# State loaded by rows and turned with a permuted identity, the first x in halves, scores of batch 0 ahead of the second x

## Chip, cores and metric

One Trainium2 chip, one of its cores. The metric is the device time of one execution in microseconds (us). The engines are TensorE (PE; PEld for its weight loads), VectorE (DVE), ScalarE (ACT), GpSimd (POOL) and SyncE (SP), which here only issues transfers.

## What is computed

Three layers in a row, all in float32:

```python
# 1: attention between x (8 batches, 8 heads, 512 rows, 64) and state (8, 8, 32, 64)
scores  = x @ state.T / 8;   a  = softmax(scores)   # each x row over 32 state rows
xread   = a @ state
scores2 = state @ x.T / 8;   a2 = softmax(scores2)  # each state row over 512 x rows
sread   = a2 @ x
x = concat([xread, sread], rows)   # -> (4608, 512)
# 2: soft mixture of experts, phi (512, 32), w1 (8, 512, 1024), w2 (8, 1024, 512)
logits = x @ phi; d = softmax(logits, over rows); c = softmax(logits, over slots)
slot_out[e] = relu((d.T @ x)[e] @ w1[e]) @ w2[e];  x = c @ slot_out
# 3: top-1 mixture of experts, w1 (8, 512, 1024), w2 (8, 1024, 512)
e = argmax(x @ w_gate); out = prob[e] * sigmoid(x @ w_output_gate)[e] * relu(x @ w1[e]) @ w2[e]
```

## The kernel before

The five engines run programs written out by hand, which meet only at semaphores (`wait_ge`, `then_inc`). Each engine, and each engine's DMA queue, keeps its written order. So the order in the file is the order of the work.

**The attention stage** is a software pipeline of 11 steps k = 0 to 10 (`STEPS`, L608 on TensorE, L891 on ScalarE, L1065 on VectorE, L396 on GpSimd). In step k batch k is turned (`turn_x`, L517 to L525: its x, 128 rows by 512 columns four times, is transposed by TensorE in 16 transposes of 128x128, four to a PSUM bank, and copied to SBUF by ScalarE at L905), batch k-1 gets its scores (`scores`, L527 to L537: 16 matmuls), batch k-2 has its scores turned (`turn_scores`) and its slot reads made (`slot_reads`, L577 to L587), and batch k-3 has its weights and logits finished. ScalarE's exponentials of `scores2` are L927, its plain copies of the scores L931. VectorE takes the row maximum before them (L1093), and the softmax over 32 (L1072, L1076, L1103, L1105).

**How x comes in.** SyncE issues the eight loads of x (1 MB each, L299) into four buffers. Batches 0 to 3 are issued at once, batch 4 to 7 each when `slot_reads` of batch b-4 is done (L296 to L298). One engine then lays each batch from its buffer into `xr` (`lay_x`, L266 to L272), from where TensorE turns it: VectorE for batches 0 and 1 (L1056, L1063), GpSimd for the others (L398). There is one `xr`, so `lay_x` of batch b waits until batch b-1 is turned.

**The preamble** (L494 to L510 on TensorE, L880 to L889 on ScalarE) stands ahead of step 0. The state is loaded as `state_n` by eight DMAs of 64 KB, in pieces of one 64-element row (256 bytes): four issued by SyncE (L292), four by ScalarE (L881). phi comes behind SyncE's four (L293), then x. TensorE waits for all nine, makes eight 128x128 transposes (L499), and ScalarE scales them by 1/8 into `stateT` (L884). TensorE then multiplies every state head by its part of phi, in 128 matmuls of 64x32 by 32 columns (L506), which ScalarE copies into `pcat` (L888). Only then does step 0 begin. In step 1 TensorE turns batch 1 and then makes the scores of batch 0.

**Weights.** Behind the first four x, SyncE issues the two small gate loads (L312, L313) and the first of 24 weight loads of 2 MB (L307). Weight load 1, 2 and 3 stand behind the loads of x of batch 4, 5 and 6. Loads 4 to 7 wait for the attention's buffers to come free, load 8 for `u_psum` (L332), the first large product behind the attention, and the later ones for buffers that the layer-2 matmuls release (L722, L740, L770). `state_n` is read again at L683, some 80 us after the preamble.

Layer 3 ends the kernel: 35 tiles of 128 rows, with bf16 hidden matmuls (L847, L848) and float32 output matmuls (L859).

The functions touched by the change:

Of the kernel before, what the change touches and what calls it, by code (L numbers as in the profile page):

```python
# [22 lines left out]
ALU = mybir.AluOpType  # L23
# [3 lines left out]
P = 128  # L27
# [3 lines left out]
G = NH // 2  # L31
# [24 lines left out]
def build(nc, x, state, phi, w1, w2, wgate, wogate, v1, v2, out, table):  # L56
    with ExitStack() as ctx:
# [32 lines left out]
        stateT = z1[:, 1024:2048].rearrange("p (b c) -> p b c", b=NB)  # L90
        ewp = [z1[:, 2048 + EWW * i:2048 + EWW * (i + 1)].rearrange("p (r w) -> p r w", w=NS + 1) for i in range(2)]
# [10 lines left out]
        z2 = sb("z2", [P, NT * ROWW])  # L102
        sr = z2[:, 0:1024].rearrange("p (b c) -> p b c", b=NB)
# [66 lines left out]
        pE, pR, pT, pL = bank[4], bank[5], bank[6], bank[7]  # L170
        pU = [bank[5], bank[7]]
# [12 lines left out]
        small_in, x_in = sem("small_in"), [sem(f"x_in{q}") for q in range(4)]  # L184
        w_in, w_used = [sem(f"w_in{q}") for q in range(NE + 1)], sem("w_used")
        v2_in, v2_ready = [sem(f"v2_in{q}") for q in range(NE)], sem("v2_ready")
        pre_psum, pre_copied = sem("pre_psum"), sem("pre_copied")
# [77 lines left out]

        def lay_x(e, b):  # L266
# [24 lines left out]
        def _(e):  # L291
            load_state(e, 0)  # L292
            e.dma_start(phi_sb[:, :, :], phi.rearrange("(g p) e -> p g e", p=P)).then_inc(small_in, 16)  # L293
# [16 lines left out]
            for b in range(4):  # L310
                load_x(b)
            e.dma_start(wg_sb[:, :, 0:NE], wgate.rearrange("(c p) e -> p c e", p=P)).then_inc(gates_in, 16)  # L312
# [181 lines left out]
        def _(e):  # L494
            e.wait_ge(consts, 1)
            e.wait_ge(small_in, 16 * 9)

            for b in range(NB):
                mm = e.transpose(pX[b // 4][:, P * (b % 4):P * (b % 4) + P], state_n[:, b, :], ident[:, :])  # L499
                if b % 4 == 3:  # L500
                    mm.then_inc(pre_psum, 1)
            e.wait_ge(pre_copied, 2)
            for b in range(NB):
                for g in range(G):
                    for i in range(2):
                        mm = e.matmul(pS[i][32 * g:32 * g + 32, NS * b:NS * b + NS],  # L506
                                      stateT[64 * i:64 * i + 64, b, 32 * g:32 * g + 32],
                                      phi_sb[64 * i:64 * i + 64, g, :], start=True, stop=True)
            mm.then_inc(pre_psum, 1)
            e.wait_ge(pre_copied, 4)  # L510
# [6 lines left out]
            def turn_x(b, pairs):  # L517
                e.wait_ge(x_laid, b + 1)
# [8 lines left out]
            def scores(b):  # L527
                e.wait_ge(xt_copied, G * b + G)
                if b >= 1:
                    e.wait_ge(st_copied, 2 * b)  # L530
                    e.wait_ge(e2t_ready, 2 * b)
# [863 lines left out]
```

## Time and profile before

| | us |
|---|---|
| runs | 523.88, 524.0, 521.13; median 523.88 |
| profiled execution | 524.51, of which the span of the trace is 522.8 |
| TensorE busy in the span | 464.9 (89%) |
| VectorE, ScalarE, GpSimd busy | 135.9, 144.4, 139.4 |

Spans, starts and durations below are of the profiled execution; starts count from the start of the span, 1.7 us (524.51 - 522.8) of the execution lie outside of it. The chain of waits is followed back from the last instruction, each step to what released it, so a stretch that is on it could not have begun earlier than it did by its own inputs. A matmul's busy time runs to its modelled end, so that overlapped matmuls count once.

### The profile page before, as it was taken

What the parts mean: (1) busy time and instruction counts of PE and PEld (TensorE: products, weight loads), DVE (VectorE), ACT (ScalarE), POOL (GpSimd) and SP (SyncE); (2) the same over time, 40 slices, a digit from 0 to 9 for tenths busy, and PEclk for the clock granted to TensorE, in tenths of its full rate; (3) what the DMA queues carried; (4) which work ended last, traced back from release to release, by engine and by line L of the source; (5) the groups of instructions that cost most, each with busy time, mean ns of one, the idle gap of its engine ahead of it and who ended that gap; (6) DMA issues with size and microseconds to landing.
All of it is one profiled execution on the core that took longest, in us unless ns stands there. A gap on an engine that the chain in (4) does not pass through costs nothing.

```text
span 522.8 us, 10083 instructions
## 1 busy us (share of the span) xinstructions
PE 464.9 (89%) x3524; PEld 253.7 (49%) x3525; DVE 135.9 (26%) x278; ACT 144.4 (28%) x330; POOL 139.4 (27%) x206
## 2 busy tenths in 40 slices
PE   4788886799847997889999999999999999999991
PEld 3567664553205444365454554554545545445440
DVE  1389899820000667110010110101101001011000
ACT  2587774301000343322121221211212212122110
POOL 2144433056000121402322323223233232232210
PEclk9999999899885798799999999999999999999997
DMA  8869736849999977876786101011011010110110
GB/s 253 278 228 322 260 101 230 319 173 369 387 390 409 396 270 291 257 239 192 243 291 222 44 26 46 26 43 43 26 46 43 26 46 23 45 43 23 41 42 2
DMA packets 42690, 88.35 MB, mean 169 GB/s; under 512 B 6142, under 2 KB 15362, under 8 KB 42656
## 3 DMA queue, kind: packets, MB, share of 16 engines
q1 hardware_dynamic: 37616, 77.27, 41.5%
q0 software_dynamic: 3952, 10.33, 5.9%
q8 instruction: 25, 0.41, 0.3%
q10 hardware_dynamic: 1088, 0.26, 0.2%
q14 instruction: 9, 0.07, 0.0%
HBM read 77.61 MB, written 10.59 MB: 169 GB/s over the span
## 4 chain that ended last, share of the span: by engine, by line
PE 78%; DVE 9%; DMA 4%; issue 3%; ACT 3%; SPq 0%; POOL 0%; DVEq 0%; POOLq 0%; ACTq 0%
PE bank L859 47%; DMA arena<-in_moe_w 4%; PE bank L848 3%; PE bank L847 3%; PE bank L722 3%; PE bank L523 3%; PE bank L740 2%; PE bank L515 2%; ACT parts L996 2%; PE bank L770 2%; PE bank L534 2%; DVE rsum L1103 1%; PE bank L787 1%; PE bank L789 1%; PE bank L788 1%
## 5 line engine op out<-in xcount | busy, mean ns | idle before, releaser
L859 PE MATMUL bank<-arena,z 128*128 x560 | 249.2, 598 | 1.0 <-DVE z L1367 0.8
L859 PEld LDWEIGHTS bank<-arena,z 128*128 128x128 f32 x560 | 103.6, 190 | 122.0 <-issue 119.9
L1367 DVE TENSOR_SCALAR z<-bank 128x512 f32<-128x512 f32 x35 | 24.2, 691 | 251.8 <-PE bank L848 251.8
L1034 ACT ACTIVATE z<-bank,tile_gate 128x512 f32<-128x512 f32 x35 | 24.0, 687 | 227.8 <-PE bank L859 227.8
L454 POOL COPY rows_to<-sidx 128x1 int32 (+1 forms) x35 | 6.3, 181 | 152.4 <-ACT z L1034 152.4
L462 POOL DMA_INDIRECT z<-token_rows,rows_from x36 | 37.9, 1054 | 29.0 <-POOL rows_from L454 29.0
L472 POOL DMA_INDIRECT out<-z,rows_to x35 | 35.7, 1019 | 29.9 <-POOL rows_to L454 29.9
L847 PE MATMUL bank<-cT,parts 128*128 128x128 bf16 x280 | 36.4, 219 | 0.5 <-issue 0.5
L848 PE MATMUL bank<-cT,parts 128*128 128x128 bf16 x280 | 36.5, 219 | 0.1
L847 PEld LDWEIGHTS bank<-cT,parts 128*128 x280 | 27.4, 98 | 1.2 <-issue 0.9
L848 PEld LDWEIGHTS bank<-cT,parts 128*128 x280 | 27.4, 98 | 1.0 <-issue 0.5
L438 POOL TENSOR_TENSOR z<-z 128x256 bf16<-128x256 f32 x8 | 6.3, 792 | 74.4 <-ACT z L990 74.3
L740 PE MATMUL bank<-arena,z 128*32 128x512 f32 x112 | 15.3, 682 | 10.1 <-DMA arena<-in_moe_w 10.1
L403 POOL TENSOR_TENSOR parts<-z,rrec 128x512 f32<-128x512 f32 x16 | 16.4, 1048 | 21.5 <-DVE rrec L1105 21.4
L523 PE MATMUL bank<-ident,z 128*128 128x128 f32 x128 | 20.1, 311 | 2.1 <-DVE z L272 1.4
L1027 ACT ACTIVATE z<-bank 128x512 f32<-128x512 f32 x35 | 20.9, 597 | 3.7 <-PE bank L848 3.7
L272 POOL COPY z<-arena 128x2048 f32<-128x2048 f32 x6 | 11.4, 1892 | 37.1 <-PE bank L523 21.3
L905 ACT ACTIVATE arena<-bank 128x512 f32<-128x512 f32 x32 | 18.0, 608 | 10.4 <-PE bank L523 10.4
L523 PEld LDWEIGHTS bank<-ident,z 128*128 128x128 f32 x128 | 16.9, 160 | 5.2 <-issue 2.3
L996 ACT ACTIVATE parts<-bank 128x512 bf16<-128x512 f32 x28 | 14.5, 600 | 15.2 <-PE bank L790 15.2
L770 PE MATMUL bank<-arena,soT 128*32 128x256 f32 x256 | 18.0, 433 | 0.3 <-DMA arena<-in_moe_w 0.3
L562 PE MATMUL bank<-ident,parts 128*128 128x128 f32 x64 | 9.9, 277 | 5.6 <-DVE z L1150 5.1
(223 smaller groups left out, 497.6 us busy)
## 6 DMA issues: line engine op xcount, KB each, us to landing
arena<-in_moe_w SPq DMA_DIRECT2D x31, 2048.0 KB, 11.6
arena<-in_x SPq DMA_DIRECT2D x8, 1024.0 KB, 7.2
parts<-in_moe_w SPq DMA_DIRECT2D x1, 2048.0 KB, 9.2
token_rows<-z SPq DMA_DIRECT2D x8, 162.0 KB, 3.2
z<-token_rows,rows_from POOLq DMA_INDIRECT x36, 2.6
out<-z,rows_to POOLq DMA_INDIRECT x35
z<-in_state ACTq DMA_DIRECT2D x4, 64.0 KB, 3.0
z<-in_state SPq DMA_DIRECT2D x4, 64.0 KB, 2.7
```

The source lines that it names most:

```text
L462: e.indirect_dma_start(row[q][:, :], None, table, bass.IndirectOffsetOnAxis(ap=rows_from[:, q:q + 1], axis=0), bounds_check=last_row, oob_ ...
L472: e.indirect_dma_start(out, bass.IndirectOffsetOnAxis(ap=rows_to[:, q % 2:q % 2 + 1], axis=0), ysb[q % 2], None, bounds_check=last_row, oo ...
L523: mm = e.transpose(pX[g % 2][:, P * j:P * j + P], xr[:, j, P * g:P * g + P], ident[:, :])
L740: mm = e.matmul(pR[32 * q:32 * q + 32, :], hTm[:, a:a + NS], w[:, c, :], start=(ex == 0 and c < 4), stop=(ex == NE - 1 and c >= 4))
L770: mm = e.matmul(pG[ex % 2][32 * q:32 * q + 32, 0:256], soT[:, c, 0:NS], w[:, c, 256 * q:256 * q + 256], start=(c == 0), stop=(c == CD - 1))
L847: e.matmul(dst, gA[:, bass.ds(ex * F + P * c, P)], cT[p][:, 0:P], start=True, stop=False)
L848: mm = e.matmul(dst, gB[:, bass.ds(ex * F + P * c, P)], cT[p][:, P:2 * P], start=False, stop=True)
L859: mm = e.matmul(pY[p][:, :], hT[p][:, c, :], arena[:, bass.ds(ex * UNIT + 512 * c, 512)], start=(c == 0), stop=(c == CF - 1))
L996: e.activation((gA if k < 2 else gB)[:, a:a + 512], bank[k][:, :], ACT.Copy)\
L1027: e.activation(hT[p][:, 0:4, :], bank[2 * p][:, :].rearrange("p (c t) -> p c t", c=4), ACT.Relu)\
L1034: e.activation(ysb[p], pY[p][:, :], ACT.Copy, scale=tile_gate[:, q:q + 1])\
L1367: e.tensor_scalar(hT[p][:, 4:8, :], bank[2 * p + 1][:, :].rearrange("p (c t) -> p c t", c=4), 0.0, None, ALU.max).then_inc(relu_v, 1)
```

## The change

- The state is loaded a second time, ahead of everything else, as `state_rows`: one DMA of 512 KB in rows of 4 KB, issued by SyncE. TensorE turns these rows by 32 matmuls of 128x64 by 64 columns (`turn_state`), in which the rows are the stationary operand and every other pair of the identity's columns (`row_of`) the moving one. ScalarE and VectorE each copy half of the result into `stateT`, with a reordering write (`state_by_row`).
- x of batch 0 is loaded in two DMAs of 512 KB (heads 0 to 3, heads 4 to 7), ahead of phi, and laid by VectorE in two copies (`lay_first_x`), after its part of the state. TensorE may turn the first two head pairs when the first half is laid.
- The multiplication of the state by phi (`phi_of_state`) moves from ahead of step 0 to the end of step 0, behind `turn_x` of batch 0, and writes banks 6 and 7. Its copies by ScalarE move behind the copies of batch 0.
- In step 1 the scores of batch 0 stand ahead of `turn_x` of batch 1.
- The eight loads of `state_n` are issued by SyncE alone, behind the x of batches 1 to 3 and ahead of the gate loads. TensorE waits for them only ahead of L683. ScalarE issues no loads any more.

```diff
--- before.py
+++ after.py
@@ -88,6 +88,7 @@
         z1 = sb("z1", [P, 3136])
         state_n = z1[:, 0:1024].rearrange("p (b c) -> p b c", b=NB)
         stateT = z1[:, 1024:2048].rearrange("p (b c) -> p b c", b=NB)
+        state_by_row = z1[:, 1024:2048].rearrange("p (c f t) -> p t c f", f=2, t=16)
         ewp = [z1[:, 2048 + EWW * i:2048 + EWW * (i + 1)].rearrange("p (r w) -> p r w", w=NS + 1) for i in range(2)]
         ew = [a[:, :, 0:NS] for a in ewp]
         U = z1[:, 1024:1536].rearrange("p (f c) -> p f c", f=2)
@@ -100,6 +101,7 @@
         tile_hot = z1[:, NT * P // 2:NT * P // 2 + NT * ST // 2].bitcast(BF16).rearrange("p (t s) -> p t s", t=NT)
 
         z2 = sb("z2", [P, NT * ROWW])
+        state_rows = z2[:, 0:1024]
         sr = z2[:, 0:1024].rearrange("p (b c) -> p b c", b=NB)
         srT = z2[:, 1024:2048].rearrange("p (f g c) -> p f g c", f=2, g=G)
         pcat = z2[:, 2048:2560].rearrange("p (b i e) -> p b i e", b=NB, i=2)
@@ -168,6 +170,7 @@
         bank = [ctx.enter_context(nc.psum_tensor(f"bank{q}", [P, 512], F32)) for q in range(8)]
         pX, pS = bank[0:2], bank[2:4]
         pE, pR, pT, pL = bank[4], bank[5], bank[6], bank[7]
+        pPhi = [bank[6], bank[7]]
         pU = [bank[5], bank[7]]
         pUT = [bank[4], bank[5]]
         pI, pF = bank[0:4], bank[7]
@@ -181,10 +184,11 @@
         zeroed, consts = sem("zeroed"), sem("consts")
         fold_ready = sem("fold_ready")
         x_laid, gates_in = sem("x_laid"), sem("gates_in")
-        small_in, x_in = sem("small_in"), [sem(f"x_in{q}") for q in range(4)]
+        small_in, phi_in, rows_in = sem("small_in"), sem("phi_in"), sem("rows_in")
+        x0_in, x0_laid, x_in = sem("x0_in"), sem("x0_laid"), [sem(f"x_in{q}") for q in range(4)]
         w_in, w_used = [sem(f"w_in{q}") for q in range(NE + 1)], sem("w_used")
         v2_in, v2_ready = [sem(f"v2_in{q}") for q in range(NE)], sem("v2_ready")
-        pre_psum, pre_copied = sem("pre_psum"), sem("pre_copied")
+        pre_psum, pre_copied, pre_copied_v = sem("pre_psum"), sem("pre_copied"), sem("pre_copied_v")
         xt_psum, xt_copied = sem("xt_psum"), sem("xt_copied")
         st_psum, nb_ready, pad_ready = sem("st_psum"), sem("nb_ready"), sem("pad_ready")
         e2t_ready, st_copied = sem("e2t_ready"), sem("st_copied")
@@ -263,6 +267,15 @@
 
             tail(4 * (LOOPS + 1))
 
+        def lay_first_x(e):
+
+            to = xr.rearrange("p j (h d) -> p h j d", h=NH)
+            half = NH // 2
+            e.wait_ge(x0_in, 16)
+            e.tensor_copy(to[:, 0:half], x_v[0][:, 0:half]).then_inc(x0_laid, 1)
+            e.wait_ge(x_in[0], 16)
+            e.tensor_copy(to[:, half:NH], x_v[0][:, half:NH]).then_inc(x_laid, 1)
+
         def lay_x(e, b):
 
             e.wait_ge(x_in[b % 4], 16 * (b // 4 + 1))
@@ -289,8 +302,13 @@
 
         @block.sync
         def _(e):
-            load_state(e, 0)
-            e.dma_start(phi_sb[:, :, :], phi.rearrange("(g p) e -> p g e", p=P)).then_inc(small_in, 16)
+            e.dma_start(state_rows, state.rearrange("b h (f t) d -> (b h f) (t d)", f=2)).then_inc(rows_in, 16)
+            half = NH // 2
+            x0 = x[0].rearrange("h (p j) d -> p h (j d)", j=J)
+            x0_sb = x_sb[0].rearrange("p (h c) -> p h c", h=NH)
+            e.dma_start(x0_sb[:, 0:half, :], x0[:, 0:half, :]).then_inc(x0_in, 16)
+            e.dma_start(x0_sb[:, half:NH, :], x0[:, half:NH, :]).then_inc(x_in[0], 16)
+            e.dma_start(phi_sb[:, :, :], phi.rearrange("(g p) e -> p g e", p=P)).then_inc(phi_in, 16)
 
             def load_x(b):
                 if b >= 4:
@@ -307,8 +325,10 @@
                 e.dma_start(slot(SLOT[u]).rearrange("p (c n) -> p c n", c=c),
                             src[ex].rearrange("(c p) n -> p c n", p=P)).then_inc(w_in[SLOT[u]], 16)
 
-            for b in range(4):
+            for b in range(1, 4):
                 load_x(b)
+            for i in range(2):
+                load_state(e, i)
             e.dma_start(wg_sb[:, :, 0:NE], wgate.rearrange("(c p) e -> p c e", p=P)).then_inc(gates_in, 16)
             e.dma_start(wg_sb[:, :, NE:2 * NE], wogate.rearrange("(c p) e -> p c e", p=P)).then_inc(gates_in, 16)
             load_w(0)
@@ -493,21 +513,31 @@
         @block.tensor
         def _(e):
             e.wait_ge(consts, 1)
-            e.wait_ge(small_in, 16 * 9)
-
-            for b in range(NB):
-                mm = e.transpose(pX[b // 4][:, P * (b % 4):P * (b % 4) + P], state_n[:, b, :], ident[:, :])
-                if b % 4 == 3:
-                    mm.then_inc(pre_psum, 1)
-            e.wait_ge(pre_copied, 2)
-            for b in range(NB):
-                for g in range(G):
+
+            def turn_state():
+
+                e.wait_ge(rows_in, 16)
+                row_of = ident[:, :].rearrange("p (c i f) -> p i c f", i=2, f=2)
+                for t in range(16):
+                    to = (pE, pR)[t // 8]
                     for i in range(2):
-                        mm = e.matmul(pS[i][32 * g:32 * g + 32, NS * b:NS * b + NS],
-                                      stateT[64 * i:64 * i + 64, b, 32 * g:32 * g + 32],
-                                      phi_sb[64 * i:64 * i + 64, g, :], start=True, stop=True)
-            mm.then_inc(pre_psum, 1)
-            e.wait_ge(pre_copied, 4)
+                        mm = e.matmul(to[64 * i:64 * i + 64, 64 * (t % 8):64 * (t % 8) + 64],
+                                      state_rows[:, D * t:D * t + D], row_of[:, i], start=True, stop=True)
+                    if t % 8 == 7:
+                        mm.then_inc(pre_psum, 1)
+
+            def phi_of_state():
+
+                e.wait_ge(phi_in, 16)
+                e.wait_ge(pre_copied, 1)
+                e.wait_ge(pre_copied_v, 1)
+                for b in range(NB):
+                    for g in range(G):
+                        for i in range(2):
+                            mm = e.matmul(pPhi[i][32 * g:32 * g + 32, NS * b:NS * b + NS],
+                                          stateT[64 * i:64 * i + 64, b, 32 * g:32 * g + 32],
+                                          phi_sb[64 * i:64 * i + 64, g, :], start=True, stop=True)
+                mm.then_inc(pre_psum, 1)
 
             def keep_clock(n, to=pE):
 
@@ -515,7 +545,10 @@
                     e.transpose(to[:, 0:P], ident[:, :], ident[:, :])
 
             def turn_x(b, pairs):
-                e.wait_ge(x_laid, b + 1)
+                if b == 0 and pairs[0] == 0:
+                    e.wait_ge(x0_laid, 1)
+                else:
+                    e.wait_ge(x_laid, b + 1)
                 for g in pairs:
                     if G * b + g >= 2:
                         e.wait_ge(xt_copied, G * b + g - 1)
@@ -526,6 +559,9 @@
 
             def scores(b):
                 e.wait_ge(xt_copied, G * b + G)
+                if b == 0:
+                    e.wait_ge(pre_copied, 1)
+                    e.wait_ge(pre_copied_v, 1)
                 if b >= 1:
                     e.wait_ge(st_copied, 2 * b)
                     e.wait_ge(e2t_ready, 2 * b)
@@ -608,6 +644,10 @@
             for k in range(STEPS):
 
                 now, scored, turned, last = (0 <= k - a < NB for a in range(4))
+                if k == 0:
+                    turn_state()
+                if k == 1:
+                    scores(0)
                 if k == NB:
                     turn_reads(0)
                 if turned:
@@ -622,14 +662,18 @@
                     turn_scores(k - 2, 1)
                 if now:
                     turn_x(k, (2, 3))
+                if k == 0:
+                    phi_of_state()
                 if last:
                     turn_a(k - 3, 1)
-                if scored:
+                if scored and k > 1:
                     scores(k - 1)
                 if k == STEPS - 1:
                     read_logits()
                 if last:
                     logits_across(k - 3)
+                if k == 2:
+                    e.wait_ge(pre_copied, 3)
                 if turned:
                     slot_reads(k - 2)
                 if last:
@@ -675,6 +719,7 @@
                 mm.then_inc(ut_psum, 1)
 
 
+            e.wait_ge(small_in, 16 * 8)
             for f in range(2):
                 e.wait_ge(ut_copied if f == 0 else ut_copied_v, 1)
                 for i in range(2):
@@ -878,15 +923,9 @@
 
         @block.scalar
         def _(e):
-            load_state(e, 1)
-            for q in range(2):
-                e.wait_ge(pre_psum, q + 1)
-                e.activation(stateT[:, 4 * q:4 * q + 4, :], pX[q][:, :].rearrange("p (b c) -> p b c", b=4),
-                             ACT.Copy, scale=SCALE).then_inc(pre_copied, 1)
-            e.wait_ge(pre_psum, 3)
-            for i in range(2):
-                e.activation(pcat[:, :, i, :], pS[i][:, 0:NB * NS].rearrange("p (b e) -> p b e", b=NB),
-                             ACT.Copy, scale=1.0 / SCALE).then_inc(pre_copied, 1)
+            e.wait_ge(pre_psum, 1)
+            e.activation(state_by_row[:, 0:8], pE[:, :].rearrange("p (t c f) -> p t c f", t=8, f=2),
+                         ACT.Copy, scale=SCALE).then_inc(pre_copied, 1)
 
             for k in range(STEPS):
                 for i in range(2):
@@ -903,6 +942,11 @@
                         if k >= 2:
                             e.wait_ge(st_psum, 2 * (k - 1))
                         e.activation(xT[k % 2][:, g, :], pX[g % 2][:, :], ACT.Copy).then_inc(xt_copied, 1)
+                if k == 0:
+                    e.wait_ge(pre_psum, 3)
+                    for i in range(2):
+                        e.activation(pcat[:, :, i, :], pPhi[i][:, 0:NB * NS].rearrange("p (b e) -> p b e", b=NB),
+                                     ACT.Copy, scale=1.0 / SCALE).then_inc(pre_copied, 1)
                 for i in range(2):
                     if 0 <= k - 2 < NB:
                         m = 2 * (k - 2) + i
@@ -1053,7 +1097,10 @@
 
         @block.vector
         def _(e):
-            lay_x(e, 0)
+            e.wait_ge(pre_psum, 2)
+            e.tensor_scalar(state_by_row[:, 8:16], pR[:, :].rearrange("p (t c f) -> p t c f", t=8, f=2), SCALE, None,
+                            ALU.mult).then_inc(pre_copied_v, 1)
+            lay_first_x(e)
             e.wait_ge(consts, 1)
             e.tensor_reduce(fold[:, 0, :], ident[:, :].rearrange("p (q s) -> p s q", q=4), AX, ALU.add)\
              .then_inc(fold_ready, 1)
```

## Rows read from the trace of the kernel before

**Rows 1.** Chain of waits, first 30 us: start, duration, engine and line.

```profile
2.72 3.27 DMA phi_sb<-in_moe_phi
...
6.13 1.95 PE bank L499 x8
...
8.75 1.56 PE bank L506 x92
...
11.05 3.85 PE bank L523 x16
...
15.00 1.24 DVE z L272
...
16.28 3.84 PE bank L523 x16
20.12 1.91 PE bank L534 x16
...
22.77 0.78 ACT arena L927 x2
```

**Rows 2.** Timeline: start, duration, instruction; in brackets the idle time before and its cause.

```profile
20.16 0.60 ACT L905 ACTIVATE arena<-bank 128x512 f32<-128x512 f32 x1 [0.26 <-PE bank L523]
...
23.61 0.66 PE L545 MATMUL bank<-ident,arena 128*128 128x128 f32 x4 [1.60 <-ACT arena L927]
...
28.80 1.10 PE L584 MATMUL bank<-arena 128*32 128x64 f32 x64
```

**Rows 3.** Timeline of SyncE's issues, the one for weight load 8.

```profile
107.51 0.37 SPq L307 DMA_DIRECT2D parts<-in_moe_w  x1
```

**Rows 4.** Chain of waits of the whole span, its longest piece behind the attention.

```profile
137.88 19.95 DMA arena<-in_moe_w
```

**Rows 5.** Busy time in stretches: length; PE, PEld, DVE, ACT, POOL; granted clock; DMA share, GB/s.

```profile
0.00:1.80 1.80, 0.00 (x0) 0.01 (x1) 0.00 (x0) 0.00 (x0) 0.89 (x8) 1.00 0.00 0
1.80:9.50 7.70, 2.69 (x80) 2.32 (x82) 0.00 (x0) 2.48 (x3) 2.67 (x17) 1.00 0.96 259
...
17.00:19.00 2.00, 2.00 (x10) 1.63 (x9) 0.20 (x1) 1.20 (x2) 0.00 (x0) 1.00 0.84 179
19.00:24.00 5.00, 3.40 (x26) 1.34 (x24) 1.29 (x2) 2.42 (x6) 1.89 (x1) 1.00 0.94 380
24.00:31.00 7.00, 6.23 (x116) 4.61 (x114) 4.81 (x8) 6.62 (x16) 1.89 (x1) 1.00 0.02 6
```

**Rows 6.** DMA issues of the first 2.7 us: the state, KB each, median us to landing.

```profile
z<-in_state SPq DMA_DIRECT2D x4, 64.0 KB, 2.7
```

**Rows 7.** Timeline: x laid by VectorE and GpSimd, a fast turn, two of SyncE's issues.

```profile
9.52 1.23 DVE L272 COPY z<-arena 128x2048 f32<-128x2048 f32 x1 [9.52 <-DMA arena<-in_x]
...
14.32 2.86 SPq L307 DMA_DIRECT2D arena<-in_moe_w  x1
...
29.96 0.37 SPq L299 DMA_DIRECT2D arena<-in_x  x1
...
35.95 1.89 POOL L272 COPY z<-arena 128x2048 f32<-128x2048 f32 x1 [2.71 <-DMA arena<-in_x]
...
39.83 1.04 PE L523 MATMUL bank<-ident,z 128*128 128x128 f32 x8
```

**Rows 8.** Groups by line, first 96 us: busy us, mean ns of one.

```profile
L1085 DVE COPY arena<-bank 128x512 f32<-128x512 f32 x16 | 10.9, 682 | 1.6 <-PE bank L562 1.6
...
L1122 DVE TENSOR_REDUCE cm<-z 128x32 f32<-128x896 f32 x1 | 1.7, 1669 | 0.0
...
L1124 DVE TENSOR_REDUCE st<-z 128x28 f32<-128x896 f32 x1 | 1.1, 1075 | 0.0
```

**Rows 9.** Line 523 in two stretches (16 to 24 us, 24.4 to 28): ns minimum, median, maximum.

```profile
L523 PE MATMUL bank<-ident,z x16: 421/421/476, 16.3 to 19.7; 128*128 128x128 f32 x16
...
L523 PE MATMUL bank<-ident,z x16: 272/272/273, 24.6 to 27.6; 128*128 128x128 f32 x16
```

**Rows 10.** Line 307's issue of 14.32 us, from issue to landing.

```profile
DMA to landing us min/median/max: 11.1/11.1/11.1
```

## Prediction

> **What bounds the kernel now.** I read the chain of waits first, for its first 30 us [rows 1]. Up to the first exponential of batch 0 (L927, at 22.77) it is one thread: phi's landing at 5.99 (behind the state), eight transposes of the state, a copy, the 128 matmuls with phi (L506), a copy, the turn of batch 0 (L523, 11.05 to 14.90), the laying of batch 1 by VectorE with TensorE idle until 16.28, the turn of batch 1, the scores of batch 0 (L534), their maximum, the exponential. x of batch 0 landed at 9.5 [rows 7], while TensorE was still at the state, so x is not late now: the preamble is. From the exponential on TensorE resumes at 23.61 [rows 2] and the steps of the attention feed one another.
>
> Is time won ahead of 22.77 kept? Two views bear on it. Weight load 8 leaves at 107.51 [rows 3], when the first product behind the attention is done, and 16 loads of 2 MB follow it as buffers come free; their stream is what the chain waits for at 137.88, for 19.95 us [rows 4]. That wait is long, but its start hangs on the attention's end, so it moves with it and hides nothing. Every later x (batches 4 to 7) is issued when an earlier batch has been read, so it moves too. I take the whole gain at L927 as kept, and the sum is the shift of L927's start.
>
> **The sum, part by part.** The changed path is: rows of the state land, 32 matmuls, VectorE's half of the copies, first half of x laid, batch 0 turned, phi, scores of batch 0, batch 1 turned, last copy, exponential.
>
> 1. *Landing of the rows.* The issue stays at 0.81, no byte moves before 1.80 [rows 5], and a 64 KB piece of the state takes 2.7 us from issue to landing [rows 6]. 0.52 MB at the 380 GB/s of the stretch in which weights (4 KB rows as well) flow [rows 5] is 1.4: 0.81 + 2.7 + 1.4 = **4.9**. The lower end is 4.2, with half of the bytes inside the 2.7; the upper end is 9.5, the landing of today's first x [rows 7], if the three first loads (1.57 MB, as much as now lies up to the end of that x) share the engines and end together. I take 4.9, as the row of the same kind of load. The Trainium skill, DMA: Bandwidth & Descriptors, "Anatomy of one DMA", gives about 2.0 us plus the bytes at 436 GB/s, an estimate of 4.0 for the landing; the sum would be 0.9 better by it.
> 2. *32 matmuls of 128x64 by 64.* L584 has the same 64 moving columns on a quarter of the array each: 64 in 1.10 [rows 2], 17 ns each. Two side by side instead of four doubles it. Those rows are at the fast pace; eight transposes take 1.04 fast [rows 7] and 1.95 in the opening [rows 1], a factor of 1.87. 32 x 17 x 2 x 1.87 = **2.0** us. Upper end: no two side by side and the full price of the opening's transposes, 1.95 / 8 = 0.24 each, 7.8 us in all. The moving operand skips every other pair of columns, for which the trace has no row. I take 2.0, since L584 is nearest in shape. 5.05 to 7.05.
> 3. *VectorE's copy with the reordering write.* A contiguous 128x512 is 0.68 (L1085), and a reduction that walks in 128-byte steps costs 1669 ns against 1075 for the same 896 elements in order [rows 8], a factor of 1.55: 1.05. I take **1.05**, the strided row being the nearest; the lower end is 0.68. ScalarE's half starts eight matmul pairs earlier and runs beside it. Until 8.15.
> 4. *x laid.* Half of 1.23 [rows 7] plus handover: 8.2 to 8.85. The first half of x has then long landed (1.05 MB at 259 GB/s [rows 5] from 1.80 is 5.9). The second, 1.57 MB, lies between 7.9 by that rate and 9.5; it is needed, laid, at 11.0, so it costs nothing.
> 5. *Batch 0 turned.* 3.85 in the opening [rows 1], 8.9 to **12.75**, against 14.90 now.
> 6. *phi and the scores, in TensorE's order.* 1.56 [rows 1] to 14.3 (phi, 64 KB behind the x halves, landed some 3 us before), then 1.91 to **16.25**. Both now lie over work that TensorE idled for: the last copy of batch 0 (0.60 [rows 2]) and the laying of batch 1, 1.24, which VectorE starts at 12.8. That cover removes the idle 1.4. ScalarE's two pcat copies end well ahead of batch 1's first. VectorE's maxima of batch 0 lie beside the turn of batch 1.
> 7. *Batch 1 turned, copied, exponential.* At the opening's pace the turn starts 16.28 now and its last copy ends 20.76 [rows 1, 2], 4.48 later: 20.73, exponential at 20.8. At the fast pace a group of four takes half of 1.04, and the copies of 0.60 with two banks become the pace: 0.52 + 0.2, then four copies, 3.1 in all, exponential at **19.4**.
>
> Which pace? The granted clock reads 1.00 in every stretch [rows 5], yet the same transpose takes 421 ns until 19.7 and 272 ns from 24.6 [rows 9]; the durations look like the lower of the clock's two levels (1.2 and 2.4 GHz), which the column doesn't show. Before the rise TensorE had worked without a break from 16.28 to 22.03; the broken work ahead (idle at 8.1, 10.3 and 14.9) brought none. In the changed kernel TensorE has no break from 8.9 on, so that at the turn of batch 1 (16.25) it has more unbroken work behind it than at any turn before, and I take that turn as fast. The Trainium skill, TensorE: Matmul & The Clock Gate, "What's actually happening", says that the low clock is the default and activity releases it, not a start of the kernel; the trace agrees in so far as the pace didn't rise in 16 us of broken work.
>
> Sum: 22.77 - 19.4 = **3.4 us**. 524.51 - 3.4 = 521.1 for the profiled execution, which lies 0.63 above the median of the three; from the median of 523.88 it is **520.5**.
>
> *Costed at nothing.* Eight state loads behind x on SyncE: their reader (L683) is 80 us off. They do push weight load 0: now it is issued at 14.32 and lands 11.1 later, at 25.4 [rows 7, 10], and the queue then rests until 31 [rows 5]. The new rows add 0.52 MB (1.4 us), and half of the 0.5 MB of 256-byte pieces that ScalarE's queue carried is now SyncE's. So it lands at 27 to 28. x of batch 4 leaves at 29.96 - 3.4 = 26.6, its bytes start some 1.3 later, so cover is nearly gone; GpSimd has laid it at 37.84 for a turn at 39.83 [rows 7], a slack of 2.0, which holds. GpSimd lays batch 2 at 19.1 to 21.0, needed at 19.4 + 1.8; next to be late is this one, by nothing yet.
>
> **Rivals.**
> - *The pace stays low until the turn of batch 1 is over.* Gain 22.77 - 20.8 = 2.0: **521.9**. For it: the turns of 11.05 to 14.90 did not suffice, and turns with small tiles and the 0.3 us gaps between them may not either. Chance 0.18.
> - *A larger gain.* Rows at 4.2 (0.7), the strided write at 0.68 (0.4), and phi and scores fast as well (L534's tiles at half of 1.91, and 0.25 of phi: 1.2): 3.4 + 2.3 = 5.7, **518.2**. Against it: all three must come together. Chance 0.20. The Trainium skill, SBUF — State Buffer, in its note on cachelines, wants two hits in each 16-byte line for full rate; by it the moving pairs are free and the 64-byte steps of step 3 are not, which speaks for the 1.05 that the rows of L1122 gave. No run here shows the pairs.
> - *The queue gives the gain back.* If weight load 0 and the 256-byte pieces, which flow at the 179 GB/s of the stretch with the gate loads [rows 5], hold x of batch 4 by more than the 2.0 of slack, each further us is lost, up to some 2: **522.5**. Chance 0.10.
> - *Slower: the first three loads land together.* The change would not do what it says. Rows at 9.5, then 2.0, 1.05, 0.65 and 3.85 as above end the turn at 17.3, and 3.5 + 3.1 later the exponential stands at 23.9: 1.1 later than now, or 2.5 at the low pace: **525.0 to 526.4**. It decides where the rows land later than 4.9 + 3.4 = 8.3. Against it: today's x of batch 0 was at 9.5 though three more x were already issued behind it, so the queue mostly keeps order. Chance 0.05.
> - *Slower: the matmuls on skipping pairs.* At 7.8 in place of 2.0 the sum is -2.4: **526.3**; it decides above 2.0 + 3.4 = 5.4 us. Chance 0.05.
>
> **How the numbers follow.** The forecast keeps 0.42, with 519.5 to 521.9 as its own spread. A measurement of this kernel can tell about 1% (5.2 us) from no change. Faster by over 1% means below 518.6: the larger gain, with half of it taken back for being on the line and as much added for the spread of the runs (2.9 us between three), and some for the forecast: 0.24. Slower by over 1% is above 529.1, where only a worse form of the two slow cases lies: 0.04. Within 1%: 0.72. The range runs from 517.5, a little beyond the larger gain, to 524.5, which leaves out the slow cases (0.10) and the lowest part of the larger gain.
>
> **What would show it.** Landing of the rows near 4.9; 32 matmuls in 2 us; VectorE's copy at 1.05; L523 starting at 8.9; phi and scores without idle time between; L523 of batch 1 at about 272 ns each; the exponential at 19.4; weight load 8 near 104.1. It is wrong if the shift at L927 isn't found again at that load, if GpSimd's laying of batches 2 or 4 holds TensorE, or if the transposes of batch 1 still take 421 ns.

## The result

| | median us | runs |
|---|---|---|
| before | 523.94 | 521.13 to 524.42 |
| changed | 535.0 | 528.38, 534.95, 535.02, 535.05, 535.92 |
| ratio changed to before | 1.0201 | 95% interval 1.0124 to 1.0278 |

Slower by 2.0%, where 520.5 was forecast. The runs fall in two groups, one near 528 and one near 535; the profiled execution is of the first (528.38, span 526.6). So two losses have to be found: 3.9 us that this profile shows against the one of before (528.38 - 524.51), and some 7 us more that most runs have on top. A second profile of the changed kernel, taken with the experiments (a0), fell in the upper group.

**The opening after.** Chain of waits of the changed kernel: start, duration, engine and line; it answers to [rows 1].

```profile
0.81 3.89 DMA z<-in_state
4.84 3.69 PE bank L524 x64
8.55 1.02 DVE z L1101
...
10.14 3.83 PE bank L556 x16
13.98 1.48 PE bank L537 x95
15.46 1.34 PE bank L570 x13
16.80 3.24 issue
20.04 1.92 PE bank L570 x3
21.95 3.78 PE bank L556 x16
...
26.35 0.68 ACT arena L971 x2
```

L524 are the state's new matmuls, L537 the multiplication by phi, L570 the scores of batch 0, L556 the turns of x, L971 the exponential. Its first one starts at 26.25 in the timeline (the chain has it from 26.35, where the copy before it ends), 3.5 later than before (22.77), where 3.4 earlier was forecast. The row to see is `issue`: TensorE stops for 3.24 us between the 13th and the 14th of 16 records of one block of matmuls. All semaphore waits of that block (L561 to L567) stand ahead of its first matmul, so no other engine can have held it.

What was moving then? The DMA view of 17.2 to 17.3 us of the same trace, queue by queue (packets, MB, share):

```profile
q8 instruction: 1, 0.02, 82.6%
```

One packet of 16 KB of instructions begins in that tenth of a microsecond and takes 1.3 us, to 18.6; TensorE resumes at 20.04. In the kernel before, the first such packet began at 13.95, when TensorE had made 149 matmul records, and TensorE did not run dry there. (A record is one line of the trace; one matmul of the source can make several.)

**TensorE's clock.** Line 570 as it runs from 16 to 16.5 us (minimum, median, maximum ns), then stretches of the windows view [rows 5 for its columns].

```profile
L570 PE MATMUL bank<-arena,z x13: 634/1030/1057, 15.2 to 16.2; 64*32 64x512 f32 x13
```

```profile
16.00:19.60 3.60, 0.80 (x13) 0.00 (x0) 0.95 (x3) 0.15 (x1) 0.00 (x0) 1.00 1.13 181
...
20.00:29.50 9.50, 8.11 (x31) 5.67 (x32) 1.11 (x2) 5.19 (x11) 1.89 (x1) 0.50 0.63 223
```

The same matmul fell from 1057 to 634 ns at 16.2: the pace had just risen when the instructions ran out. After the stop the granted clock reads 0.50, the lower level, for the whole stretch to 29.5. So the turn of batch 1 (21.95) and half of step 2 ran slow, for a reason other than a cold start.

**Kept to the end?** SyncE's issue of weight load 8, and the long wait, answering to [rows 3, 4]:

```profile
111.34 0.37 SPq L325 DMA_DIRECT2D parts<-in_moe_w  x1
```

```profile
141.90 19.93 DMA arena<-in_moe_w
```

Load 8 is 3.83 later than before, the span 3.87 longer, and the wait as long as it was (19.93 against 19.95). What the opening loses is kept, as it would have kept a gain. From load 8 to the end of the span it is 415.3 us in both.

### The profile page after: what moved, and what is told of

Its sections match the earlier page's. It is cut to its first block, busy times and chain, and to the rows that moved or that the text cites. A ratio compares the mean times of both kernels' runs of the same rounds, so it can differ in the third digit from the quotient of the medians.

```text
span 526.6 us, 10201 instructions
## 1 busy us (share of the span) xinstructions
PE 469.2 (89%) x3580; PEld 257.0 (49%) x3581; DVE 136.9 (26%) x280; ACT 144.1 (27%) x329; POOL 139.4 (26%) x206
## 4 chain that ended last, share of the span: by engine, by line
PE 77%; DVE 10%; DMA 5%; issue 4%; ACT 3%; POOL 0%; DVEq 0%; POOLq 0%; ACTq 0%
PE bank L904 47%; DMA arena<-in_moe_w 4%; PE bank L892 3%; PE bank L893 3%; PE bank L556 3%; PE bank L767 3%; PE bank L570 2%; PE bank L785 2%; PE bank L815 2%; ACT parts L1040 2%; PE bank L545 2%; DVE rsum L1150 1%; PE bank L832 1%; PE bank L834 1%; DVE rmx L1119 1%
## 5 line engine op out<-in xcount | busy, mean ns | idle before, releaser
L944 ACT ACTIVATE arena<-bank 128x512 f32<-128x512 f32 x32 | 18.0, 609 | 17.3 <-PE bank L556 17.3
L556 PE MATMUL bank<-ident,z 128*128 128x128 f32 x128 | 20.6, 316 | 1.6 <-DVE z L275 1.6
L556 PEld LDWEIGHTS bank<-ident,z 128*128 128x128 f32 x128 | 17.6, 164 | 4.2 <-issue 2.3
L1040 ACT ACTIVATE parts<-bank 128x512 bf16<-128x512 f32 x28 | 14.5, 599 | 15.2 <-PE bank L835 15.2
```

The source lines that it names most:

```text
L556: mm = e.transpose(pX[g % 2][:, P * j:P * j + P], xr[:, j, P * g:P * g + P], ident[:, :])
L1040: e.activation((gA if k < 2 else gB)[:, a:a + 512], bank[k][:, :], ACT.Copy)\
```

## The experiments

Two theories. **A**: TensorE's instructions come in by DMA in pieces, and in dense stretches of short matmuls they come late. **B**: the loss is contention between loads in a later stage. The baseline of each is the kernel before on the same chip (medians 522.9 to 524.0).

**a0: the changed kernel again**

> The changed kernel once more, for the spread of its runs (528.38 once, about 535 otherwise) and a second profile. Theory A (late instructions: TensorE's instructions are fetched by DMA, and in the scores of batch 0 they come too late): an idle time of about 3 us put down to 'issue' inside L570 between 16 and 21 us again, and where the time is near 535 a longer stretch at the lower granted clock behind it than the 10.2 us (19.7 to 29.9) of the first profile; 6.6 us more of time need some 13 us more of it. Theory B (the loss lies in a later stage, in DMA contention between weights and x): L971's first start is as in the first profile (26.35) and the added time lies behind it at the full granted clock.

Median 534.37, profile 533.38. The opening stall is there (3.87 us inside L570, at the same record), and the exponential at 24.22. But weight load 8 leaves at 108.27, only 0.8 later than before. The rest is behind it: 423.3 us to the end, against 415.3. Timeline of its TensorE:

```profile
109.37 0.84 PE L728 MATMUL bank<-z 32*32 32x64 f32 x64 [0.17 <-ACT z L999]
110.14 1.53 PE L736 MATMUL bank<-z 128*32 128x128 f32 x16
111.60 0.67 PE L728 MATMUL bank<-z 32*32 32x64 f32 x42
116.00 0.49 PE L728 MATMUL bank<-z 32*32 32x64 f32 x22 [3.73 <-issue]
```

The first profile of the changed kernel, the same place:

```profile
114.65 0.85 PE L728 MATMUL bank<-z 32*32 32x64 f32 x64
```

A second stall of the same kind, again in the middle of a block, at the 1589th matmul record. Behind it the lower clock, in the windows view of a0:

```profile
112.00:114.50 2.50, 0.27 (x10) 0.11 (x8) 0.00 (x0) 0.00 (x0) 2.50 (x2) 0.97 1.02 392
114.50:124.50 10.00, 8.50 (x62) 4.61 (x66) 0.78 (x3) 0.45 (x2) 9.58 (x7) 0.50 0.16 59
```

So the two groups are, by these two profiles, the runs without and with this second stall. My expectation asked for a longer slow stretch in the opening; it was the wrong place. The part of A that said "late instructions" holds, B, as it was put, falls: the added time is behind load 8, but behind a stop and at the lower clock, where B asked for the full one.

When is the packet late there? In the first profile it began at 110.2, ahead of load 8's issue (111.34), with nothing else moving. In a0 it began at 113.5, behind load 8's issue (108.27), when weights flowed at 392 GB/s, and took 0.9. The 2 MB of load 8 were in the queues first. The later profiles repeat it. Where the second stall came (a0, a2, d1) the packet began 5.2 to 5.3 us behind the issue of load 8; in the changed kernel's first profile and in a1, a3, c1 and e1 it began 0.4 to 1.4 us ahead of it, and there was no second stall.

**Where the stops lie.** Count in each trace all of TensorE's records, that is matmuls, weight loads, and its register and semaphore instructions. The fourteen profiles have 20 stops of 0.3 us and more in the first 130 us that are put down to `issue`, and each of them comes behind the same numbers of instructions:

| TensorE instructions before the stop | matmul records before it | stops, us |
|---|---|---|
| 449 | 220 to 222 | changed 3.24, a0 3.87, a1 3.87, a2 1.07, a3 1.84, c4 2.74, d1 0.34, d3 4.21, e1 3.57 |
| 705, 961, 1217 | 345, 468, 591 | a2 2.13, 2.54, 1.00 |
| 1473 | 714 | before 1.53 |
| 1729 | 842, 843 | c2 0.99, c3 1.23, d2 1.50 |
| 3265 | 1589 | a0 3.73, a2 3.47, d1 3.72 |
| 3521 | 1716 | d2 0.35 |

All of these numbers are 449 plus a multiple of 256. The stops lie at borders that come every 256 instructions, whatever block of the program stands there. The one of the kernel before, in its chain of waits:

```profile
56.95 1.53 issue
```

**a1: the loads of state_n at the end of the x loads**

```diff
-            for i in range(2):
-                load_state(e, i)
             e.dma_start(wg_sb[:, :, 0:NE], ...
...
             load_x(7)
+            for i in range(2):
+                load_state(e, i)
```

> The eight small loads of state_n issued behind x of batch 7 instead of ahead of the gate loads. Theory A with the queue as the cause of the delay: the 16 KB instruction packet moves before 16 us instead of at 17.25, the idle time inside L570 falls from 3.24 to under 1 us, the exponential of batch 0 starts at 19.5 to 22 instead of 26.35, time 518 to 522. Rival A2 (the fetch takes its time under any load, since the first weight load now fills the queue in the place of the small pieces): idle time of 2.5 to 4 us stays, time 527 to 536. Theory B: no change in the opening, 526 to 536.

530.05, ratio 1.0122 (1.0036 to 1.0207). Chain of waits of its opening:

```profile
14.05 3.87 issue
```

The stall is as long without the 256-byte pieces as with them. A2 holds, whose ranges for both the stop and the time are met: whatever fills the queues will do, x and weights too.

**a2: phi behind the turn of batch 1**

```diff
-                if k == 0:
+                if k == 1:
                     phi_of_state()
```

(with its two copies moved to VectorE, behind the maxima of batch 0)

> The multiplication of the state by phi (128 short matmul records with as many weight loads) moved from ahead of the scores of batch 0 to behind the turn of batch 1; its two copies go to VectorE. Theory A with the burst of short instructions as what runs ahead of the fetch: no idle time by 'issue' over 1 us before 18 us, the exponential of batch 0 at 19 to 21, time 517.5 to 521.5. Rival A2 (the stall belongs to the amount of time since the start, the packet comes at 17.25 and TensorE can't go on beyond its first instructions before 20 us): the exponential at 23 to 25, time 524 to 533. Theory B: 526 to 536.

534.55, no ratio settled. The exponential started at 19.54, inside A's 19 to 21: so there was no stall ahead of it. (The sum's 19.4 had phi ahead of the exponential too.) The total lies 13 us above A's range, 1.5 above A2's and inside B's. The profile (533.92) shows why, in its chain of waits:

```profile
20.02 1.07 issue
...
27.50 2.13 issue
...
37.12 2.54 issue
...
46.89 1.00 issue
```

The stalls moved into the next dense blocks, phi itself (20.02) and the slot reads of the following steps (64 short records each), and the one of record 1589 was there too (3.47).

**a3: scores of batch 0 behind the turn of batch 1 again**

```diff
-                if k == 1:
-                    scores(0)
...
-                if scored and k > 1:
+                if scored:
```

> The scores of batch 0 back behind the turn of batch 1, all else as changed. Theory A: TensorE reaches the end of the instructions it holds (some 449 records) in the slow transposes of batch 1, so the idle time falls to under 1.5 us, but the scores and the maximum are on the path again: exponential of batch 0 at 22.5 to 24.5, time 522.5 to 527. Theory B: as the changed kernel, 528 to 536.

530.53, ratio 1.0188 (1.0105 to 1.0272), runs from 523.2 to 536.33. Timeline:

```profile
15.91 0.63 PE L556 MATMUL bank<-ident,z 128*128 128x128 f32 x4 [0.34 <-ACT arena L942]
18.38 0.60 PE L556 MATMUL bank<-ident,z 128*128 128x128 f32 x4 [1.84 <-issue]
```

Other work stands at this point of the program, and the stop comes at the same count: behind 220 matmul records, where it was 221. The place is counted in instructions, not tied to the block. In slow transposes less is lost (1.84, where A said under 1.5), and the exponential starts at 20.76, earlier than A said. The profiled run, 523.2, has no second stall and lies in A's range; the median does not, it lies in B's, and no profile shows what the three slower runs had on top.

**c1, c2: filler in the kernel before.** The filler is a row of small matmuls on the identity, spread over eight tiles of the array, which TensorE makes while it waits for the state.

```diff
             e.wait_ge(consts, 1)
+            for n in range(28):          # c2: 64
+                i, g = n % 2, n // 2 % 4
+                e.matmul((pT, pL)[i][32 * g:32 * g + 32, 384:416], ident[64 * i:64 * i + 64, 32 * g:32 * g + 32],
+                         ident[64 * i:64 * i + 64, 0:NS], start=True, stop=True)
```

> The kernel before with 28 small matmuls (112 TensorE records with their weight loads, the number that the change adds), result unused, put where TensorE waits for the state anyway. Theory A (what costs time is where in the program TensorE reaches the end of the instructions it holds; seen at matmul records 221 and 1589 of the changed kernel): no cost in the opening itself, but an idle time of about 3.5 us inside L683 or L691 near 108 us, as the changed kernel shows at record 1589, in most runs, and 527 to 532 us. Rival C (the position of these places doesn't matter, the loss is tied to the change's own order and loads): 521 to 525.

> The same filler with 64 matmuls, 256 records, so that every later instruction stands where it did in steps of 256 (one 16 KB packet of 64-byte instructions). Theory A with steps of 256 instructions: back to 521 to 525, the stalls where the kernel before has them. Theory A without that step: anywhere between 523 and 532. Rival C: 521 to 525.

c1: 522.93, ratio 1.0006 (0.9969 to 1.0042). A missed: with every later instruction where the changed kernel has it, none of ten runs was above 525.43. The position alone does not make a stall. In its profile the packet for record 1589 began at 106.3, 0.4 us ahead of load 8's issue at 106.72. c2: 523.15, 0.998 (0.9938 to 1.0021), which both theories gave, so that it tells nothing by itself.

**c3: the changed kernel with 36 filler matmuls** (the same loop, 36 in place of 28)

> The changed kernel with 36 filler matmuls (144 records, which with the change's 112 make 256) ahead of the state's matmuls. Theory A: the later instructions stand as in the kernel before; no idle time over 1 us inside the scores of batch 0 and none near 113 us; exponential of batch 0 at 18.5 to 20.5, time 517 to 521. Rival C: as the changed kernel, 528 to 536.

**519.72**, ratio **0.9941** (0.9908 to 0.9973), ten runs from 518.13 to 522.22. Faster than before, and some 15 us faster than the changed kernel, with more work in it. Chain of waits:

```profile
9.71 3.58 PE bank L560 x16
13.29 1.22 PE bank L541 x78
14.51 0.94 PE bank L574 x16
17.49 1.08 ACT arena L948 x2
18.57 0.68 ACT arena L975 x2
```

L560 turns, L541 is phi, L574 the scores: 16 records in one piece. The exponential starts at 18.46, load 8 leaves at 102.50 (before 107.51), and from there it is 414.3. The filler brings the first two packets forward, from 17.3 and 26.5 to 8.6 and 16.8: TensorE had its first 193 instructions, one border of 256 ahead of the stop, behind it at 5.63, where the changed kernel had them at 13.99.

The state's turn takes as long as without filler (3.71), but phi and the scores take 2.16 together, at the fast pace, where the sum had 3.47 at the slow one. So the 3.7 us below the kernel before (523.46 - 519.72) are those of the change and the filler together. One stop is left, 1.23 us at 53.78, behind 1729 instructions; c2, the kernel before with as many more instructions, has it too (0.99).

**c4: the filler only behind the attention** (36 matmuls behind `keep_clock(8)`, ahead of L693)

> The changed kernel with the same filler (144 records) only behind the attention, ahead of L693, where TensorE waits anyway. Theory A: the idle time of 3 to 4 us inside the scores of batch 0 stays, the one of 3.7 us near 113 us (record 1589) is gone, so that all runs lie at 526 to 529 and none at 535. Rival C: 528 to 536 as before.

527.08, 1.0065 (1.0029 to 1.0102); ten runs from 523.33 to 528.83, none near 535. The opening keeps its stall:

```profile
15.33 2.74 issue
```

This separates the two losses: the second stall is worth some 7 us (534.4 in a0 to 527.1 here, the kernels before at 523.2 and 523.5), the first and what hangs on it 7 more (527.1 to 519.7, of which 3.7 is below the kernel before).

**d1: loads held back while the packet is due**

```diff
             for b in range(1, 4):
+                if b == 2:
+                    e.wait_ge(st_psum, 1)
                 load_x(b)
```

> The changed kernel, with SyncE holding the loads of x of batch 2 and 3, and all that stands behind them, until the first half of the scores of batch 0 is made, so that the DMA engines are nearly idle when TensorE's next instructions are asked for. Theory A with the loads in the queues as the cause of the late packet: the packet moves by 15 us, the idle time inside the scores of batch 0 falls under 1.2 us, exponential of batch 0 at 18.5 to 21.5; time 519 to 524, with the stall at record 1589 still possible (then 526 to 531). Rival D (the packet is late by itself, since it is asked for late): idle time of 2.5 to 4 us stays, 527 to 536.

531.12, 1.016 (1.0119 to 1.0201). The time is above A's, the mechanism is A's: the packet began at 13.6, on idle DMA engines, took 0.96, and of the stop at the same border 0.34 us is left:

```profile
15.78 1.04 PE L572 MATMUL bank<-arena,z 64*32 64x512 f32 x3 [0.34 <-issue]
```

When the packet began, TensorE had made 119 matmul records of the 221 that it makes before this border. The changed kernel made its 119th at 14.32, and its packet began at 17.28: if it is asked for at the same place, it waited some 3 us behind the loads (an estimate). The exponential is at 19.83, as expected. What was won went elsewhere, in the chain of waits:

```profile
15.48 5.76 DMA arena<-in_x
...
112.38 3.72 issue
```

x of batch 2 is now late by 5.76 us, and the second stall came.

**d2: filler, and the scores behind the turn of batch 1**

> The changed kernel with the 36 filler matmuls, and the scores of batch 0 back behind the turn of batch 1. Theory A with every part of the change worth what the sum gave it: the scores and the maximum return to the path, 1.5 to 2.5 us later at the exponential than with filler alone (18.46), 521 to 523. Rival E (the reordering of the scores gives nothing, the gain of 3.7 us with filler is the state's): exponential within 0.7 us of 18.46, 518.5 to 520.5.

520.22, 0.9961 (0.9937 to 0.9984). The exponential is at 18.77, 0.3 behind c3's, and the medians are 0.5 apart: rival E. Against the kernel before on its own chip the gain is 2.7 us here (522.94 - 520.22) and 3.7 in c3, with intervals that overlap, so the reordering of the scores is worth 1 us at most by these runs, and the rest of the change, with the filler, makes the gain.

**d3: 12 filler matmuls**

> The changed kernel with 12 filler matmuls (48 records) in place of 36. Theory A: the end of the held instructions (record 221 counted from the start, filler included) now falls at the end of the multiplication by phi, the stall stays at 2.5 to 4.5 us, time 527 to 536. Rival F (the filler helps because TensorE is busy earlier and its clock rises earlier, not by where the instructions lie): no idle time over 1 us, 518 to 522.

523.53, 0.9995 (0.9959 to 1.0031), runs from 519.22 to 528.59. The profile is of the slowest of these and has the stall behind record 222:

```profile
14.28 4.21 issue
```

So filler as such does not remove it, against F. The record count fits A: the border did not move with the filler. But the median is in neither range, and the runs below 522 cannot have lost so much. Inconclusive: the faster runs have no profile, and whether the packet is in time may differ from run to run. What F says of the clock stays possible for a part of c3's gain, as its fast phi and scores show; it does not explain the stops.

**e1: weight load 8 issued 0.8 us later**

```diff
-            e.wait_ge(u_psum, 2)
+            e.wait_ge(ut_psum, 2)
             for u in range(8, 21):
```

> The changed kernel, with weight load 8 issued when the two transposes behind the first large product are done (ut_psum) instead of at the product's end, about 0.8 us later. Theory A (at record 1589 TensorE's instruction packet is late where it is asked for just behind the issue of weight load 8, and in time where it is asked for just ahead of it): the packet now goes ahead in every run, no idle time by 'issue' near 112 us; the stall in the scores of batch 0 stays; 525 to 530 in all runs and none above 531. Rival G (the runs near 535 have another cause): median 533 to 536.

525.78, 1.0042 (1.0009 to 1.0075), eight of ten runs from 524.21 to 528.48, the others at 531.07 and 534.08. A held but for these two, and two runs just below 525. In the changed kernel, 7 of nine runs were above 533 (four of five at first, three of four in a0), here one of ten. The packet began at 109.5, load 8's issue at 110.87, and record 1589 passed:

```profile
113.24 0.85 PE L728 MATMUL bank<-z 32*32 32x64 f32 x64
```

The opening is unchanged and still stalls, in the timeline of the same run:

```profile
19.46 1.05 PE L570 MATMUL bank<-arena,z 64*32 64x512 f32 x3 [3.57 <-issue]
```

One semaphore, at a load issued later, is worth 9 us of the median (534.4 to 525.8). That it does so by letting 16 KB go first is argued from where the packet stands in the profiles with and without the stop. In this one profile it would have been ahead of a load issued 0.8 us sooner too.

## Why the prediction was wrong

By its own steps, as the profile of the changed kernel has them:

- Step 1, *landing of the rows*, 4.9: it was 4.70. Right. The estimate of 4.0 by the Trainium skill, DMA: Bandwidth & Descriptors, "Anatomy of one DMA", was too early; the formula there is for loads that GpSimd issues, and this one is SyncE's.
- Step 2, *32 matmuls*, 2.0 us: **3.69**. Mis-sized by 1.7. The profile has 64 records for 32 matmuls of the source. A float32 matmul makes two records and a transpose one, which the profile of before showed too: 64 matmuls in the source of L506 (the text on the kernel before calls them 128), 128 in the row. My 17 ns of L584 were the price of a record and I multiplied them by matmuls. Per record it is 3.69 / 64 = 58 ns; from the same rows I should have had 17 x 2 x 1.87 = 64. No cost of the skipped pairs of columns is seen, so the slow rival of 7.8 us falls. The Trainium skill, SBUF — State Buffer, in its note on cachelines, has such pairs at full rate, and the trace agrees.
- Step 3, *VectorE's copy with the reordering write*, 1.05: 1.02. Right, against 0.68 in order.
- Steps 4 and 5, *x laid, batch 0 turned*, 3.85: 3.83, and at 13.98 instead of 12.75, by step 2.
- Step 6, *phi and the scores in one piece until 16.25*: **this step failed**. They ended at 21.95, 5.7 later. I asked of each what data it waits for and not whether TensorE has the instructions. Of the 5.7, 3.24 are the stall, 1.2 came with step 2, and the rest is the scores' own time, 3.26 in place of 1.91. Placed together, phi (128 records in 1.5 us, and as many weight loads) and the scores are the fastest stretch of instructions in the opening, and the change's 56 more records bring the end of the held ones into it, while the DMA engines are full (share 1.13 from 16.0 to 19.6). In the kernel before TensorE had 449 instructions behind it only at 27.8, long after the packet (13.95 to 15.11).
- Step 7, *the turn of batch 1 fast*: the clock had risen by 16.2, as forecast, and was lost in the stall; from the turn to the exponential it took 4.3 in place of 3.1. In c3, without the stall, the exponential is at 18.46 where 19.4 was forecast.
- *The gain is kept*: right, for a loss. But a new cost came at 112 us, which no step had: TensorE's program had moved by the change's 112 records, so that another packet was due just when load 8 leaves.

Of the 14.5 us between forecast and median (535.0 - 520.5), 6.9 are in the opening (26.25 against 19.4), and c4 prices the second stall at 7.

The rivals had the queue giving back some 2 us through x of batch 4. The queue did take, but from the one load that is in no list of the kernel's. The wait in the trace of before, 1.53 us put down to `issue` near 57 us, is of this kind and was there to be read. Without the two stalls (c3) it is 3.7 us (523.46 - 519.72), where the sum said 3.4. That they lie so close is partly luck: the state's matmuls took 1.7 more than the sum had, phi and the scores 1.3 less, with a filler that the sum did not have, and the rows landed 0.5 sooner (4.35 against 4.9).

The Trainium skill, Runtime: NRT & Kernel Launch, "Instruction fetch mechanics", says that instructions come in blocks of 16 KB by a DMA of their own while the current block runs, and that crossing a block is "mostly hidden". The 16 KB packets agree; hidden they were not, at 2.7 to 4.2 us in the opening of six profiles.

**Open.** What decides, for the same instruction count, whether the packet is asked for ahead of load 8 or behind it was not measured; the moment of asking shows in no view. It hangs on a race of about a microsecond. The rows of the packets name no engine; they are put down to TensorE because each of the 20 stops ends 1.2 to 1.6 us behind the end of such a packet, and because the stops lie at steps of 256 of TensorE's instructions. How the 7 us of the second stall split into 3.7 of stop and the slow clock behind it was not tried apart.

## What to carry to other kernels

Where a chain of waits says `issue` inside a block of like instructions, look for a 16 KB packet of the instruction queue just ahead: the engine has run out of program. Count its instructions up to the stop: here the stops lay at 449 and every 256 behind it. What helped here was filler well ahead of it (c3), slow work at the border, in part (a3), and a large load that leaves a moment later (e1); faster data does not help. When a change adds or moves instructions on TensorE, every later such place moves with it, so test the change with a little filler in idle time before judging it: here that was the difference between 2% slower and 0.6% faster, some of which is the filler's own. Price matmuls per record of the profile, and count how many records one matmul of the source makes.

## What the runs showed of the hardware

- A packet of 16 KB of instructions took 0.9 to 1.5 us in the first 125 us. On idle DMA engines it cost TensorE 0.34 us (d1); with loads queued TensorE stood for 2.74 to 4.21 us at the first border (changed, a0, a1, c4, d3, e1), 1.84 in slow transposes (a3), and 1.07 with phi behind the turn of batch 1 (a2). It went on 1.2 to 1.6 us behind the packet's end (18.60 to 20.04; in a0 17.03 to 18.37).
- TensorE's stops for instructions lay behind 449 of its instructions or a multiple of 256 further on, all 20 that thirteen profiles show (c1 shows none).
- Behind each stop of 2.7 us and more the granted clock fell to 0.50, for 3.4 (e1) to 13.7 us (a1); in the changed kernel from 20.0 to 29.5, in a0 from 114.5 to 124.5.
- Float32 matmuls of 128x64 by 64 columns, two side by side, in which the moving operand takes every other pair of columns: 58 ns per record at the slow pace.
- ScalarE's copy from PSUM with a write in steps of 64 bytes took 1.07 us for 128x512, against 0.60 in order; VectorE's 1.02 against 0.68.
